# Gates and values computed by rows of x, column means given up, in a windowed-attention and MLP kernel

### What does this kernel compute?

```python
x = attention(q, k, v)                      # (2, 768, 512), local window of 96, 8 global keys
x_prev = shift_by_one_token(x)
xk = mu_k * x + (1 - mu_k) * x_prev
xr = mu_r * x + (1 - mu_r) * x_prev
k = max(xk @ w_k, 0)                        # 512 -> 1024
r = sigmoid(xr @ w_r)                       # 512 -> 512   the gates
x = r * ((k * k) @ w_v)                     # 1024 -> 512  the values
mu, var = mean(x, -1), mean((x - mu) ** 2, -1)
xn = (x - mu) / sqrt(var + 1e-6) * g_ln
out = x + max(xn @ w_ch1, 0) @ w_ch2        # 512 -> 2048 -> 512
```

### What does the change do?

Gates (r) and values (v) are computed like y before: the 128 tokens of x (of h) are stationary, 512 columns of weights move, and the results have tokens on the partitions. One helper, `pe_by_token`, does r, v and y. r goes to the banks of y, v to all four of the other banks at once. VectorE multiplies v by the gates token tile by token tile, straight into the residual, takes the row statistics from it and negates the mean; ScalarE subtracts the mean; TensorE transposes the centred tiles after the first unit that follows v (`pe_turn`), and ScalarE and VectorE split the transposed z into its high and low part. The eight matmuls of the column mean, the transposes of x during c, the copies of x to the residual and the split of x1 are gone. The next block's eight mixes are made in the first three units of v (three, three, two) rather than two in each of four, on ScalarE ahead of the weights. Ten operations for setup become eight. Left out below: declarations, the waits of the setup, and the bodies of the functions that are removed, which the listing above shows.

```diff
-        gate = sb("gate", [P, C, TB])
-        x1 = sb("x1", [P, C, TB])
+        gate = sb("gate", [P, TT, TB])
         z_hi, z_lo = (sb(n, [P, C, TB + 16], F32R)[:, :, 0:TB] for n in ("z_hi", "z_lo"))
-        x1_hi, x1_lo = z_hi, z_lo
-        x1_tok = sb("x1_tok", [P, TT, TB])
+        x1_tok = [sb(f"x1_tok{i}", [P, TT, TB]) for i in range(2)]
 ...
-            for tile in ((2 * i, 2 * i + 1) if kind in "krc" else (i,) if kind == "v" else ()):
+            for tile in ((2 * i, 2 * i + 1) if kind in "kc" else range(TT) if kind == "v" and i == 0 else ()):
                 G_USE[(kind, blk, tile)] = len(G_USE)
-            if u - 1 in V_LAST:
-                G_USE[("mean", V_LAST[u - 1], 0)] = len(G_USE)
-            HALVES.append((HALVES or [0])[-1] + (kind in "krc"))
+            HALVES.append((HALVES or [0])[-1] + (kind in "kc"))
         G_ORDER = list(G_USE)
+        MIX_IN = (((0, 2), (2, 1)), ((3, 1), (4, 2)), ((6, 2),), ())
+        BY_TOKEN = {"r": RU, "v": VU, "y": YU}
 
         def g_bank(use):
             return bank[:, use % 4, :]
+
+        def token_bank(kind, blk, tt):
+            return g_bank(G_USE[("v", blk, tt)]) if kind == "v" else bank[:, 4 + tt, :]
+
+        def z_bank(blk, c):
+            return g_bank(G_USE[("v", blk, c)]) if blk == NBLK - 1 else bank[:, 4 + c, :]
 
 ...
+            if kind in BY_TOKEN:
+                src = {"r": w_r, "v": w_v, "y": w_ch2}[kind]
+                x, shape = src.rearrange("(c p) n -> p c n", p=P)[:, 2 * i:2 * i + 2, :], dict(c=2)
             else:
-                src = {"k": w_k, "r": w_r, "c": w_ch1}[kind]
+                src = {"k": w_k, "c": w_ch1}[kind]
 ...
         def pe_half(pe, u, ft):
             kind, i, blk = UNITS[u]
+            if kind == "c" and blk == NBLK - 1 and i == 0:
+                pe.wait_ge(z_lo_done, C * NBLK)
 ...
+        def pe_token_ready(pe, kind, blk, f, tt):
+            if kind == "r":
+                if f == 0 and tt == 0:
+                    if blk:
+                        pe.wait_ge(z_lo_done, C * blk)
+                    else:
+                        pe.wait_ge(xT_done, CELLS)
+                pe.wait_ge(x_hi, 2 * C * blk + C + f + 1)
+                pe.wait_ge(x_lo, 2 * C * blk + C + f + 1)
+            elif kind == "v":
+                if f == 0:
+                    pe_bank_free(pe, G_USE[("v", blk, tt)])
+                pe.wait_ge(h_lo_done, FK * blk + f + 1)
+            else:
+                if f == 0 and tt == 0:
+                    pe.wait_ge(gate_done, TT * min(blk + 2, NBLK))
+                    if blk:
+                        pe.wait_ge(o_evac, TT * blk)
+                pe.wait_ge(up_lo_done, FC * blk + f + 1)
+
+        def pe_by_token(pe, u):
+            kind, i, blk = UNITS[u]
             hi, lo = whi[u % NW], wlo[u % 2]
-            use = G_USE[("v", blk, i)]
-            o = g_bank(use)
+            x_hi_, x_lo_ = {"r": (xm_hi[:, C:2 * C, :], xm_lo[:, C:2 * C, :]), "v": (h_hi, h_lo), "y": (up_hi, up_lo)}[kind]
+            done = {"r": r_done, "v": v_done, "y": y_done}[kind]
+            last = i == BY_TOKEN[kind] - 1
+            order = [(kk, tt) for tt in range(TT) for kk in range(2)] if last else [(kk, tt) for kk in range(2) for tt in range(TT)]
             pe.wait_ge(w_hi, u + 1)
-            pe.wait_ge(h_lo_done, FK * (blk + 1))
 ...
-            pe.wait_ge(up_lo_done, FC * blk + 2 * i + 2)
             for n, (kk, tt) in enumerate(order):
                 f = 2 * i + kk
-                w = slice(kk * TB, (kk + 1) * TB)
 ...
-                pe.matmul(o, up_lo[:, f, ts], hi[:, w], start=False, stop=False, skip_group_check=True)
+                w, ts = slice(kk * TB, (kk + 1) * TB), slice(tt * P, (tt + 1) * P)
+                o, end = token_bank(kind, blk, tt), last and kk == 1
+                pe_token_ready(pe, kind, blk, f, tt)
+                pe.matmul(o, x_hi_[:, f, ts], hi[:, w], start=f == 0, stop=False, skip_group_check=True)
+                pe.matmul(o, x_lo_[:, f, ts], hi[:, w], start=False, stop=False, skip_group_check=True)
                 if n == 0:
                     pe.wait_ge(w_lo, u + 1)
-                ins = pe.matmul(o, up_hi[:, f, ts], lo[:, w], start=False, stop=end, skip_group_check=True)
+                ins = pe.matmul(o, x_hi_[:, f, ts], lo[:, w], start=False, stop=end, skip_group_check=True)
                 if n == 2 * TT - 1:
                     ins.then_inc(unit, 1)
                 elif end:
-                    ins.then_inc(y_done, 1)
+                    ins.then_inc(done, 1)
+
+        def pe_turn(pe, blk):
+            pe.wait_ge(centred, TT * (blk + 1))
+            if blk == 1:
+                pe.wait_ge(o_evac, TT)
+            for c in range(C):
+                for tt in range(TT):
+                    ins = pe.transpose(z_bank(blk, c)[:, tt * P:(tt + 1) * P], gate[:, tt, c * P:(c + 1) * P], ident[:, :])
+                ins.then_inc(z_turned, 1)
 
 ...
-                if kind == "y":
-                    pe_y(pe, u)
-                elif kind == "v":
-                    pe_v(pe, u)
+                if kind in BY_TOKEN:
+                    pe_by_token(pe, u)
                 else:
-                    pe_krc(pe, u)
+                    pe_kc(pe, u)
                 if u - 1 in V_LAST:
-                    pe_column_mean(pe, V_LAST[u - 1])
-                if kind == "c" and i == 1:
-                    pe_by_tokens(pe, blk)
+                    pe_turn(pe, V_LAST[u - 1])
 ...
         def act_mix(ac, blk, n0, count=2):
             for n in range(n0, n0 + count):
                 c, m = n % C, 2 * C * blk + n
-                if n >= 2:
+                if m >= 2:
                     ac.wait_ge(x_lo, m - 1)
-                elif blk == 1:
-                    ac.wait_ge(x_lo, 2 * C)
-                else:
-                    ac.wait_ge(z_lo_done, C * (blk - 1))
 ...
+        def token_full(eng, u, tt):
+            kind, _, blk = UNITS[u]
+            if tt < TT - 1:
+                eng.wait_ge({"r": r_done, "v": v_done, "y": y_done}[kind], (TT - 1) * blk + tt + 1)
+            else:
+                eng.wait_ge(unit, u + 1)
+
 ...
-            elif kind == "r":
 ...
-                ac.activation(x1_hi[:, tile, :], x1[:, tile, :], ACT.Copy).then_inc(x1_hi_done, 1)
             else:
                 ac.activation(up_hi[:, tile, :], g_bank(use), ACT.Relu).then_inc(up_hi_done, 1)
 
-        def act_centre(ac, blk, c0):
-            for c in (c0, c0 + 1):
-                ac.wait_ge(xc, C * blk + c + 1)
-                ac.activation(z_hi[:, c, :], flat(x_f[c % 2][:, :, :]), ACT.Copy, scale=gln[:, c:c + 1]).then_inc(z_hi_done, 1)
+        def act_gate(ac, u):
+            blk = UNITS[u][2]
+            if blk:
+                ac.wait_ge(z_turned, C * blk)
+            for tt in range(TT):
+                token_full(ac, u, tt)
+                ac.activation(gate[:, tt, :], token_bank("r", blk, tt), ACT.Sigmoid).then_inc(gate_done, 1)
+
+        def act_centre(ac, blk):
+            for tt in range(TT):
+                ac.wait_ge(less_mean_done, TT * blk + tt + 1)
+                ac.activation(gate[:, tt, :], x1_tok[blk % 2][:, tt, :], ACT.Identity, bias=less_mean[:, tt:tt + 1]).then_inc(centred, 1)
+
+        def act_z(ac, blk):
+            for c in range(C):
+                ac.wait_ge(z_turned, C * blk + c + 1)
+                ac.activation(z_hi[:, c, :], z_bank(blk, c), ACT.Copy, scale=gln[:, c:c + 1]).then_inc(z_hi_done, 1)
 
 ...
             for u in range(NU):
                 kind, i, blk = UNITS[u]
-                if kind != "y":
+                if u - 2 in V_LAST:
+                    act_z(ac, V_LAST[u - 2])
+                if kind in "kc":
                     act_evacuate(ac, u, 0)
-                if kind in "krc":
                     act_evacuate(ac, u, 1)
+                elif kind == "r" and i == 0:
+                    act_h(ac, blk, FK - 1)
+                elif kind == "r" and i == RU - 1:
+                    act_gate(ac, u)
+                if kind == "v" and blk + 1 < NBLK:
+                    for n, count in MIX_IN[i]:
+                        act_mix(ac, blk + 1, n, count)
+                        act_mix_hi(ac, blk + 1, n, count)
                 if u + NW < NU:
                     act_weights(ac, u + NW)
-                if kind == "v" and blk + 1 < NBLK:
 ...
-                    act_token_copies(ac, blk, 2 * i - 2)
+                if u in V_LAST:
+                    act_centre(ac, blk)
 ...
-            elif kind == "r":
 ...
-                ve.tensor_tensor(x1_lo[:, tile, :], x1[:, tile, :], x1_hi[:, tile, :].bitcast(F32), ALU.subtract).then_inc(x1_lo_done, 1)
             else:
                 ve.wait_ge(up_hi_done, FC * blk + tile + 1)
                 ve.scalar_tensor_tensor(up_lo[:, tile, :], g_bank(use), 0.0, up_hi[:, tile, :].bitcast(F32), ALU.max, ALU.subtract).then_inc(up_lo_done, 1)
 
-        def dve_centre(ve, blk, c0):
 ...
-            for c in (c0, c0 + 1):
```

(179 more changed lines are left out.)

18 lines of the change are left out of this document (1 added, 17 removed).

### Where does the old version spend its time?

The page is one execution under the profiler, slowest core; times in us unless marked ns, Lnnn a source line. Parts: engine busy times, 40 slices in busy tenths (PEclk is TensorE's granted clock), DMA queues, the critical chain, the costliest instruction groups (busy, mean ns, idle before and its releaser), DMA issues.

```text
span 537.0 us, 7679 instructions
## 1 busy us (share of the span) xinstructions
PE 528.2 (98%) x2776; PEld 427.2 (80%) x2776; DVE 219.8 (41%) x530; ACT 254.9 (47%) x509; POOL 235.1 (44%) x169
## 2 busy tenths in 40 slices
PE   6999999999999999999999999999999999999997
PEld 5878787888878888888888788888888888888885
DVE  6898884524883142200158841322334013221002
ACT  6789884655775344312147764454223114433110
POOL 3467665335334434435344335334443435335341
PEclk9999999999999999999999999999999999999999
DMA  5756651232322223232343232233342234232202
GB/s 176 195 155 193 197 168 42 79 118 78 100 91 85 79 85 112 79 114 81 88 147 119 82 115 79 79 101 96 81 115 78 79 117 156 80 113 84 83 36 78
DMA packets 51736, 56.85 MB, mean 106 GB/s; under 512 B 4081, under 2 KB 40945, under 8 KB 51697
## 3 DMA queue, kind: packets, MB, share of 16 engines
q1 hardware_dynamic: 49824, 53.20, 32.3%
q10 hardware_dynamic: 1872, 3.15, 1.6%
HBM read 53.19 MB, written 3.15 MB: 105 GB/s over the span
## 4 chain that ended last, share of the span: by engine, by line
PE 95%; DVE 1%; ACT 1%; issue 1%; DVEq 0%
PE bank L593 14%; PE bank L649 8%; PE bank L580 8%; PE bank L582 8%; PE bank L648 8%; PE bank L652 8%; PE bank L585 6%; PE bank L587 6%; PE bank L548 4%; PE bank L528 4%; PE bank L610 4%; PE bank L613 4%; PE bank L609 4%; PE bank L513 4%; PE bank L631 1%; PE bank L536 1%
## 5 line engine op out<-in xcount | busy, mean ns | idle before, releaser
L467 POOL TENSOR_TENSOR wlo<-raw,whi 128x1024 fp32r<-128x1024 f32 x78 | 188.4, 2416 | 253.8 <-PE bank L593 144.6
L723 ACT ACTIVATE whi<-raw 128x1024 fp32r<-128x1024 f32 x75 | 79.2, 1056 | 90.3 <-PE bank L652 90.3
L920 DVE SCALAR_TENSOR_TENSOR up_lo<-bank,up_hi 128x512 fp32r<-128x512 f32 x48 | 33.2, 692 | 109.3 <-ACT up_hi L769 109.3
L580 PE MATMUL bank<-z_hi,whi 128*128 128x512 f32 x192 | 75.9, 395 | 0.0
L649 PE MATMUL bank<-whi,up_lo 128*128 128x512 f32 x192 | 75.7, 394 | 0.0
L648 PE MATMUL bank<-whi,up_hi 128*128 128x512 f32 x192 | 75.6, 394 | 0.0
L582 PE MATMUL bank<-z_lo,whi 128*128 128x512 f32 x192 | 75.6, 394 | 0.0
L652 PE MATMUL bank<-wlo,up_hi 128*128 128x512 f32 x192 | 75.5, 393 | 0.0
L769 ACT ACTIVATE up_hi<-bank 128x512 fp32r<-128x512 f32 x48 | 28.7, 597 | 75.1 <-PE bank L593 75.1
L585 PE MATMUL bank<-up_lo,whi 128*128 128x512 f32 x144 | 57.2, 397 | 0.9 <-DVE x_f L929 0.9
L587 PE MATMUL bank<-up_lo,whi 128*128 128x512 f32 x144 | 56.7, 394 | 0.0
(11 more groups left out here) (104 smaller groups left out, 759.0 us busy)
## 6 DMA issues: line engine op xcount, KB each, us to landing
raw<-in_moe_w_ch SPq DMA_DIRECT2D x48, 512.0 KB, 3.5
qk_cell<-in_qk_cells SPq DMA_DIRECT2D x24, 308.0 KB, 3.9
raw<-in_moe_w_k SPq DMA_DIRECT2D x12, 512.0 KB, 3.5
raw<-in_moe_w_v SPq DMA_DIRECT2D x12, 512.0 KB, 3.8
v_cell<-in_v_cells SPq DMA_DIRECT2D x24, 192.0 KB, 2.4
raw<-in_moe_w_r SPq DMA_DIRECT2D x6, 512.0 KB, 3.5
out<-x_tok ACTq DMA_DIRECT2D x12, 256.0 KB, 2.4
counts_i<-in_n_local ACTq DMA_DIRECT2D x1, 1.0 KB, 2.4
```

The costliest lines, as they stand in the source:

```text
L467: po.tensor_tensor(wlo[u % 2][:, :], raw[u % NW][:, :], whi[u % NW].bitcast(F32), ALU.subtract).then_inc(w_lo, 1)
L580: pe.matmul(o, hi[:, a], z_hi[:, c, :], start=c == 0, stop=False, skip_group_check=True)
L723: ac.activation(whi[u % NW], raw[u % NW][:, :], ACT.Copy).then_inc(w_hi, 1)
```

### How long did it take before?

| | before |
|---|---|
| median of 3 runs | 539.01 us |
| the profiled execution itself | 539.06 us |
| its span in the profile | 537.0 us |
| TensorE matmuls (PE) busy | 528.2 us, 98% of the span, 2776 instructions |
| VectorE (DVE) busy | 219.8 us, 41% |
| ScalarE (ACT) busy | 254.9 us, 47% |
| GpSimd (POOL) busy | 235.1 us, 44% |
| share of PE in the chain that ended last | 95% |
| granted TensorE clock | 1.00 |

### What did the forecast say?

TensorE was taken as the bound, busy 98% of the span. From 539.0 us, 5.5 for the column mean and 1.3 for its wait left 532.2, perhaps 0.2 less from setup; expected 532.1 us, between 531.0 and 534.2.

### Did it help?

Change in run time: -0.53%.

| | before | after |
|---|---|---|
| median of 5 runs | 539.11 us (538.98 to 539.72) | 536.24 us (536.06 to 536.75) |
| ratio after / before | | 0.9947, 95% interval 0.9932 to 0.9961 |
| span of the profiled execution | 537.0 us | 534.0 us |
| granted TensorE clock | 1.00 | 1.00 |

A forecast was written before the change was run, and what follows sets the result against it.

The forecast's parts named there:

- TensorE's matmuls cost the same whichever operand is stationary: In r and v: 24 matmuls of 512 columns per unit before and after, starting every 0.23 us.
- the eight matmuls of the column mean: On TensorE, removed from each block: 1.84 us saved per block, 5.5 us for three blocks.
- the old wait in the third k unit: Second half of k1's third unit waits for the mean's bank; removing it saves 0.6 us, with k2 1.3 us together.
- The setup: Shorter setup at the kernel's start: some 0.2 us more might be saved, not counted in the sum of 532.2 us.
- the slack of 1.8 us before the transposes: After v: last tile centred at 3.8 us, transposes after one k unit at 5.6 us, so TensorE would not wait.
- the chain of a tile: VectorE's product and statistics, about 0.69 us each, with two tiny operations: about 1.8 us per tile of v.
- ScalarE's centring behind it: ScalarE centres v's fourth tile in about 0.6 us, finishing 3.8 us after v ends.
- the time of the eight mixes: Next block's mixes during v: about 18 us, just fitting ahead of the work on v's tiles.
- a way to the other side: Pressed mixes and late weight rounding make TensorE wait 3 us per early block and at v2: near 541 us; slower: 0.04.

### Why was the prediction wrong: the mixes' durations were taken without GpSimd beside them?

The prediction added up what TensorE would lose and forecast 532.1 us, between 531.0 and 534.2; the kernel took 536.24 us. The main cause: in blocks 0 and 1, three of VectorE's operations for the next block's mixes (a mix is one tile of xk or xr, two operations of ScalarE and two of VectorE) stood still beside GpSimd's low weights, 5.5 us per block. TensorE then waited for the centred tiles. With GpSimd's low weights of the eight units in question cut to an eighth of their columns, the kernel took 532.39 us.

- That TensorE's matmuls cost the same whichever operand is stationary, and that the eight matmuls of the column mean were worth 1.84 us per block, was right. In the last block, which has no mixes beside it, the change brings 1.8 us; a matmul of 512 columns takes 394 to 395 ns before and after.
- That the old wait in the third k unit goes (the mean held a PSUM bank until all tiles were centred; 0.6 us in each of two blocks) was right: the second and third k unit together took 0.57 and 0.63 us less. With the shortened low weights TensorE took 6.84 us less than before, from k's first matmul to the last of the kernel; the forecast for the mean and this wait was 5.5 + 1.3 = 6.8 us.
- The setup, thought worth some 0.2 us more, brought nothing: the first unit of k started 0.25 us later than before in the two profiles.
- The step that failed is the slack of 1.8 us before the transposes. It rested on two sizes. One was the chain of a tile (product with the gates, statistics, mean), which was right: 1.75 us against 1.8. ScalarE's centring behind it took 0.73 us against 0.6, within what the prediction had allowed. The other was the time of the eight mixes, said to "take about 18 us" and to "just fit" ahead of v's first full tile. They ended 21.8 us behind the start of v; in the run with the shortened low weights it was 17.1 us, with 1.2 us left before the first product and 1.7 us before the transposes. The size had been worked from durations of about 0.7 us, measured where VectorE's mixes found GpSimd idle. In the changed kernel three operations of the mixes in each early block start while GpSimd makes a unit's low weights, stand still until it is done and last 2.1, 2.7 and 2.9 us instead of 0.7; that is 5.5 us of standing still in each of the two blocks (in block 1 a fourth loses 0.6 us). So the first product with the gates starts at 142.4 us, 3.4 us after the 139.0 at which it starts without the holds; the last tile is centred at 150.2 us where the transposes could start at 148.8, and TensorE loses 1.45 us there and 0.25 us at the next k's first unit, in two blocks: 3.4 of the 4.1 us between 532.1 and 536.24. Of the rest, 0.35 us is the setup (0.25 us late where 0.1 us of gain was counted), and 0.25 us came back with the holds gone but shows as no wait.
- That this is the cause is shown both ways. With GpSimd's low weights of eight units cut to an eighth of their columns the kernel took 532.39 us, within 0.3 us of the 532.1 forecast, with all mixes where they are. With these still cut, and GpSimd kept as busy as before by filling a spare tile, which reads nothing, it took 532.34 us (a fill is also another kind of operation, which no run separates from the reading). With all low weights whole and 2.0 us more of GpSimd's reading behind each of six units it took 542.97 us, part of it by a lower clock. With the transposes one unit later, and the mixes still held up, it took 533.51 us.
- The Trainium skill states the rule in "SBUF — State Buffer", section "Who interferes with whom": "A DVE instruction with two SBUF inputs contends with a GpSimd instruction that reads SBUF, not with one that only writes it". The same section calls what the two engines share "an exclusive lock" and says "Issue order, not op shape, decides who blocks." By that rule the traces agree in both halves: 0.75 us became 2.9 us beside GpSimd's difference of two tiles, and stayed 0.75 us beside its fills. They agree on the order too: GpSimd's difference went from 2.4 to 2.6 us and more where a mix had started first.
- The row was there to be seen. In the trace of before, VectorE split v times the gates into a high and a low part, an operation with two inputs in SBUF. It is this one, from VectorE's groups between 118 and 200 us:

```profile
L917 DVE TENSOR_TENSOR z_lo<-x,z_hi 128x512 fp32r<-128x512 f32 x4 | 6.3, 1565 | 2.8 <-ACT z_hi L767 2.8
```

  It takes 1.57 us where operations of its shape take 0.69. Before the change this operation met GpSimd's low weights in each unit of v and stood still for them, and the mixes, which came behind it, found GpSimd idle. The change took that operation away and put a mix in its place.
- The prediction named a way to the other side: TensorE waiting 3 us per early block for weights or centred tiles, and as much again at the last v, 541 us in all. Its centred tiles that come late are what happened, at about half the size: 1.7 us per early block instead of 3, and nothing at the last v. The prediction gave it a small chance and left it out of the range, and it did not name GpSimd in it.

### What carries over to other kernels?

A duration read from a trace holds only beside the neighbours it had there. Before VectorE operations with two SBUF inputs are moved in time, look at what GpSimd reads in the new place, and look in the old trace for groups whose mean is well above others of the same shape: they are where the two may already meet. Then compare the holds with the slack of the chain they stand in. Here the mixes had 1.2 us before the first product and the centring another 1.7 us before the transposes, and holds that made the last mix 4.7 us late used up both. Giving the consumer one unit more brought 2.7 us here, for moving one call on three engines. Timing such operations behind GpSimd's work is the other way, which no run here tried.

### What did the runs show of the hardware that was not expected?

- After a wait of 3.3 us at the first unit of k in block 0 (the run with more reading by GpSimd) TensorE came back at half its clock: in this table of stretches of that run, whose seventh figure is the granted clock, it is 0.50, the level of 1.2 GHz, and matmuls of 512 columns start every 0.43 us instead of 0.23, thirteen of them; later it is back at 1.00. In block 1 seven matmuls did so behind a wait of the same 3.3 us.

```profile
146.40:151.60 5.20, 5.20 (x12) 4.05 (x13) 4.89 (x13) 2.55 (x4) 1.94 (x1) 0.50 0.29 104
...
156.50:162.00 5.50, 5.50 (x26) 4.48 (x25) 4.32 (x7) 3.92 (x7) 0.99 (x1) 1.00 0.26 95
```

- With the next block's mixes put back two in each unit of v, where the kernel took 541.25 us, one idle stretch of 2.8 us left the clock at 1.00 and the transposes took 1.7 us; the next, of 3.0 us, was followed by a clock of 0.54 and transposes of 3.1 us:

```profile
152.10:153.80 1.70, 1.68 (x15) 1.68 (x16) 1.22 (x2) 1.42 (x3) 0.00 (x0) 1.00 0.29 37
...
302.00:304.90 2.90, 2.90 (x15) 2.90 (x16) 1.99 (x3) 2.62 (x5) 0.00 (x0) 0.54 0.53 181
```

  Waits of nearly the same length gave both. The times of that kernel scatter over 5 us, where those of the other changed kernels stay within 1.5. The waits of 1.3 us in the changed kernel never cost clock in its profile.
- The hold is mutual but not even. GpSimd's operation of 2.4 us lasts 2.6 to 2.85 us where a mix has already started, so it loses less than the 0.75 us of that mix; the mix that comes second, behind an operation of 2.4 us, loses up to 2.1 us.
